# Attention's rows kept in SBUF, natural and reversed, with each batch's DFT between the next batch's tiles

## The chip, the cores and the metric

The kernel runs on one core of a Trainium2 chip. The metric is the device time of one execution in microseconds (us), median of the runs shown. The engines are TensorE (PE in the views, PEld its weight loads), VectorE (DVE), ScalarE (ACT), GpSimd (POOL) and SyncE (SP), which here issues DMAs. Each engine has its own queue, which it executes in order; semaphores order the queues among one another.

## The reference, cut to what matters

```
# q, k, v: [4, 8, 576, 64] fp32
scores = scale * (q @ k^T)          # scale = 1/8
mask   = (rel >= 0) & (rel < 64)    # each row sees itself and the 63 before
attn   = softmax(where(mask, scores, -1e9)); o = attn @ v
x = o as [4, 576, 512]
# moe
u  = x + real(fft(fft(x, axis=1), axis=2))
un = (u - mean) / sqrt(var + 1e-6)
x  = u + relu(un @ w_ch1) @ w_ch2          # 512 -> 2048 -> 512
# moe2
u  = x + mix over the 576 rows (576 -> 256 -> 576, relu)
out = u + relu(u @ w_ch1b) @ w_ch2b        # 512 -> 1536 -> 512
```

Only the real part of the DFT over rows and channels is wanted. It is computed from sums and differences of x with x reversed (row s with row 576 - s, channel c with channel 512 - c): a product with a table by sequence, then one with a table by channel.

## The kernel before, in words

Every fp32 matrix product is three products of operands split in a high and a low part (`product`, L619): high by high on L621, the mixed ones on L622 and L623. The high part is a rounding copy, the low part a subtraction.

**Attention.** A batch has 576 rows, that is tiles of 128, 128, 128, 128 and 64 rows, and there are 20 tiles. For each tile PE transposes q and k (`transpose_qk`, L629), multiplies them (`scores`, L641: per head, a block of 64 rows by its 128 keys), transposes the probabilities (`transpose_probs`, L654) and multiplies them with v (`values`, L664). ACT copies q and k out of PSUM (`copy_qk`, L856), copies v shifted by half a tile (`shift_values`, L863), and does one exp over 1024 columns, then one copy of the transposed probabilities (`probs`, L878). DVE adds the mask, takes the maximum and subtracts it (`softmax`, L1029), and divides by the row sum (`normalise`, L1043); the row sum comes out of the product with v, which has a column of ones. SP loads q, k and v (pieces of 64 numbers, 256 bytes) and stores the rows to DRAM as x_mid (`store_attention`, L321).

**DFT.** For each batch and each of three chunks of rows SP loads x_mid in natural order (`load_rows`, L354) and POOL gathers it reversed with an indirect DMA (`gather`, L516). POOL makes the even part (`even`, L546), DVE the odd part and the folds over channels (`odd`, L1013; `fold`, L1019). ACT and DVE split these in parts (`eo_high`, L913; `eo_low`, L1076), PE multiplies by the sequence table, ACT and DVE split the result y, PE multiplies by the channel table (`dft`, L705), ACT copies the sine half (L931) and DVE and POOL add the cosine and sine halves to the natural and the reversed rows (`add_dft`, L1081; `add_mirror`, L529). The rows go to DRAM as u_mid, stored by SP or scattered by POOL (`scatter`, L538).

**First MLP and after.** 18 blocks of rows pass through layernorm, transposes (`flip`, L732) and `mlp_products` (L745). Weights w1 and w2 are loaded in four parts each (`load_w1`, L292; `load_w2`, L298) and POOL splits them in 16 pieces each (`split_w1`, L496; `split_w2`, L501; instructions on L492 and L494). The second half, moe2, follows in the same manner.

The order on each engine is written out by hand. PE's order in attention is `attention` (L676) in a loop over batches; the DFT of batch 0 begins when the attention of batch 3 is done. POOL first splits the DFT's tables and then all 16 pieces of w1, which overlap attention; w2 follows behind the DFT.

## Time and profile before

| what | value |
|---|---|
| time, median of 3 runs | 992.86 us (991.96 to 994.24) |
| profiled execution, span | 991.4 us |
| PE busy over the span | 919.2 us, 93% |
| DVE busy | 364.7 us, 37% |
| ACT busy | 224.8 us, 23% |
| POOL busy | 196.7 us, 20% |
| DMA packets | 90434, of them 59212 under 512 bytes; 80.23 MB |

The span runs from the first to the last instruction of the profiled execution, which is 1.5 us under the median. Busy time is time in which an instruction of the engine was executing; it is an average over stages with different limits, so the views by stage say more than the table.

### The profile page before, as it was taken

To read this page: it belongs to the slowest core of one execution; us is meant where nothing else is said; L and a number is where in the kernel's file an instruction comes from. 1 tells how busy PE (TensorE), PEld (TensorE's weight loads), DVE (VectorE), ACT (ScalarE), POOL (GpSimd) and SP (SyncE) were. 2 spreads that over 40 slices of the span, in tenths; PEclk is the share of its full clock that TensorE was granted. 3 is DMA by queue.
4 is the path that set the end of the run, shared out by engine and by line. 5 is a ranking of instruction groups with operands and counts; after the bars stand their busy time and mean duration, and the time that the engine had idled before them with its cause. 6 is when DMAs were issued, how large, how long until landed. Compare 5 with 4: busy or idle time off the path is not lost.

```text
span 991.4 us, 14950 instructions
## 1 busy us (share of the span) xinstructions
PE 919.2 (93%) x5808; PEld 826.2 (83%) x5808; DVE 364.7 (37%) x626; ACT 224.8 (23%) x407; POOL 196.7 (20%) x204
## 2 busy tenths in 40 slices
PE   5777666789999999999999999999999999999997
PEld 4666566689999899999999998888999989999996
DVE  5898877862222222222222222452221212121211
ACT  4777722221111111111111111321111111111110
POOL 0964126789400000000000089000000000000000
PEclk8999977799999999999999999999999999999999
DMA  9999324361110010010100333673010101010000
GB/s 235 242 233 217 119 64 127 113 224 59 46 64 1 1 63 0 27 36 0 64 1 1 129 120 145 213 255 116 1 64 1 64 0 63 0 44 20 32 1 32
DMA packets 90434, 80.23 MB, mean 81 GB/s; under 512 B 59212, under 2 KB 62092, under 8 KB 90392
## 3 DMA queue, kind: packets, MB, share of 16 engines
q1 hardware_dynamic: 88856, 74.93, 25.9%
q0 software_dynamic: 1536, 4.72, 1.4%
q8 instruction: 29, 0.48, 0.2%
q14 instruction: 13, 0.11, 0.0%
HBM read 56.02 MB, written 23.61 MB: 80 GB/s over the span
## 4 chain that ended last, share of the span: by engine, by line
PE 78%; issue 5%; ACT 5%; DVE 4%; DMA 4%; POOL 2%; SPq 1%; DVEq 0%; ACTq 0%; POOLq 0%
PE ps L623 25%; PE ps L622 25%; PE ps L621 24%; DMA xB<-x_mid,mirror 2%; ACT sc L881 2%; PE ps L660 2%; PE ps L742 1%; PE ps L636 1%; ACT vo L871 1%; DVE eo L1025 1%; ACT vo L868 1%; DMA ubE<-u_out 1%; ACT kT L860 1%; ACT qT L860 1%; PE ps L672 0%
## 5 line engine op out<-in xcount | busy, mean ns | idle before, releaser
L1196 DVE SCALAR_TENSOR_TENSOR hl<-ps,hh 128x384 fp32r<-128x384 f32 x168 | 93.7, 558 | 453.7 <-ACT hh L948 453.7
L621 PE MATMUL ps<-unh,w1h 128*128 128x384 f32 x672 | 228.7, 340 | 0.8 <-DVE unl L1172 0.7
L623 PE MATMUL ps<-unh,w1l 128*128 128x384 f32 x672 | 226.2, 337 | 0.0
L622 PE MATMUL ps<-unl,w1h 128*128 128x384 f32 x672 | 225.5, 336 | 0.0
L948 ACT ACTIVATE hh<-ps 128x384 fp32r<-128x384 f32 x168 | 82.7, 492 | 539.7 <-PE ps L623 539.7
L623 PE MATMUL ps<-w2h,hl 128*128 128x512 f32 x504 | 199.2, 395 | 0.0
L622 PE MATMUL ps<-w2l,hh 128*128 128x512 f32 x504 | 198.9, 395 | 0.0
L621 PE MATMUL ps<-w2h,hh 128*128 128x512 f32 x504 | 195.9, 389 | 0.0
L621 PEld LDWEIGHTS ps<-unh,w1h 128*128 128x128 f32 x672 | 126.3, 188 | 7.0 <-DVE unl L1172 1.5
L622 PEld LDWEIGHTS ps<-unl,w1h 128*128 128x128 f32 x672 | 126.3, 188 | 5.4
L623 PEld LDWEIGHTS ps<-unh,w1l 128*128 128x128 f32 x672 | 126.1, 188 | 0.0
L623 PEld LDWEIGHTS ps<-w2h,hl 128*128 128x128 f32 x504 | 94.5, 188 | 20.1
L622 PEld LDWEIGHTS ps<-w2l,hh 128*128 128x128 f32 x504 | 94.5, 187 | 16.3
L621 PEld LDWEIGHTS ps<-w2h,hh 128*128 128x128 f32 x504 | 94.7, 188 | 15.4
L492 POOL CAST w1h<-w_raw 128x512 fp32r<-128x512 f32 x28 | 21.1, 753 | 322.8 <-DMA w_raw<-in_moe_w_ch 322.8
L1172 DVE TENSOR_TENSOR unl<-ps,unh 128x512 fp32r<-128x512 f32 x36 | 24.8, 690 | 61.5 <-ACT unh L831 61.5
L660 PE MATMUL ps<-ident,sc 128*128 128x128 f32 (+1 forms) x160 | 20.7, 273 | 26.4 <-ACT sc L881 26.4
L621 PE MATMUL ps<-seqh,eoh 128*128 128x290 f32 x60 | 23.6, 393 | 20.6 <-DVE eol L1078 17.8
L660 PEld LDWEIGHTS ps<-ident,sc 128*128 128x128 f32 (+1 forms) x160 | 16.7, 144 | 30.6 <-issue 30.6
L494 POOL TENSOR_TENSOR w1l<-w_raw,w1h 128x512 fp32r<-128x512 f32 x28 | 38.7, 1381 | 2.2
L831 ACT CAST unh<-ps 128x512 fp32r<-128x512 f32 x36 | 21.0, 586 | 69.3 <-PE ps L742 69.3
L494 POOL TENSOR_TENSOR w2l<-w_raw,w2h 128x512 fp32r<-128x512 f32 x28 | 36.2, 1291 | 2.2
(115 smaller groups left out, 1009.2 us busy)
## 6 DMA issues: line engine op xcount, KB each, us to landing
w_raw<-in_moe_w_ch SPq DMA_DIRECT2D x8, 1024.0 KB, 6.6
w_raw<-in_moe_w_ch SPq DMA_DIRECT2D x8, 768.0 KB, 4.6
xt<-x_out SPq DMA_DIRECT2D x20, 256.0 KB, 3.6
ub<-u_mid SPq DMA_DIRECT2D x6, 768.0 KB, 4.5
x_out<-ub SPq DMA_DIRECT2D x6, 768.0 KB, 3.6
q_in<-in_q SPq DMA_DIRECT2D x16, 256.0 KB, 5.7
k_in<-in_k SPq DMA_DIRECT2D x16, 256.0 KB, 4.7
v_in<-in_v SPq DMA_DIRECT2D x16, 256.0 KB, 3.8
```

What stands on the lines that cost most here:

```text
L492: pool.tensor_copy(hi, raw).then_inc(pool_step, 1)
L494: pool.tensor_tensor(lo, raw, hi.bitcast(F32), ALU.subtract).then_inc(done, 1)
L621: mm(out_, lhs[0], rhs[0], start=first, stop=False)
L622: mm(out_, lhs[0], rhs[1], start=False, stop=False)
L623: return mm(out_, lhs[1], rhs[0], start=False, stop=last)
L660: last = nc.tensor.transpose(ps[:, 2 + g // 4, P * (g % 4):P * (g % 4) + rows], sc[0:rows, t % 3, g, :], ident[0:rows, 0:rows])
L831: act.copy(unh[slot][:, :, P * s_:P * s_ + P], ps[:, bank, :].rearrange("p (a b) -> p a b", b=P))\
L860: last = act.copy(dst, ps[:, bank, :].rearrange("p (a b) -> p a b", b=P)[:, :, 0:rows])
L881: act.activation(sc[0:rows, t % 3, :, :], sc[0:rows, t % 3, :, :], ACT.Exp, scale=float(D) ** -0.5).then_inc(probs_ready, 1)
L948: act.activation(hh_[:, j % 2, :], ps[:, j % 4, 0:BLK], ACT.Relu).then_inc(m["h_hi"], 1)
L1172: tt(unl[slot][:, :, P * s_:P * s_ + P], ps[:, bank, :].rearrange("p (a b) -> p a b", b=P), unh[slot][:, :, P * s_:P * s_ + P].bitcast(F32 ...
L1196: nc.vector.scalar_tensor_tensor(hl_[:, j % 2, :], ps[:, j % 4, 0:BLK], 0.0, hh_[:, j % 2, :].bitcast(F32), ALU.max, ALU.subtract)\
```

## The change

Attention writes its rows to two SBUF buffers, xs[0] and xs[1], by turns of the batch. Tiles 0 and 1 of a batch hold rows 0 to 255 in natural order, tile 2 holds rows 256 to 320, and tiles 3 and 4 hold the other rows reversed, so that row s and row 576 - s stand on one partition. The store to x_mid, the loads and the gather are gone. To get reversed rows, q is copied reversed by ACT, and v is loaded in nine pieces of up to 128 rows (the keys that the blocks need, `A_KEYS`), some rows of it twice; the copies of v on ACT are gone. The masks are five instead of two.

The softmax no longer subtracts the maximum on DVE. The maximum goes negated into eight exps per tile, one for each head, as their bias, and each exp also gives its row sum; the scale moves into the copy of q. Transposes of q, of k and of the probabilities share PSUM banks 2 and 3; the values use bank 4; the DFT uses banks 5 to 7.

The DFT of a batch no longer has a stretch of its own. Its steps stand between the attention tiles of the next batch in the queues of PE, ACT, DVE and POOL; the DFT of the last batch stands alone behind the last tile. The layernorm of the first MLP block moves into the tiles of the last batch. Of the 32 pieces of w1 and w2, eight are split during attention and 24 after it. w1 lies in SBUF by groups of 128 columns and each group has a DMA of its own.

The diff, cut to its core (in the order SP, POOL, PE, ACT, DVE):

```diff
-KT = -(-(HALF + 1) // P)
-KC = HALF + 2
+KT = 3
+KC = HALF + 34
+K_ROWS = (P, P, 65)
+A_ROWS = (P, P, HALF + 33 - 2 * P, P, P)
+A_KEYS = ((-WIN, 0), (WIN, 2 * WIN), (193,), (321, 257), (449, 385))
...
-    x_mid_all = nc.dram_tensor("x_mid", [B + B * S, C], F32, kind="Internal").ap()
...
+            def load_v(n):
+
+                b, t = divmod(n, NT)
+                need(sp, att_ready, n - NT + 1)
+                for key in A_KEYS[t]:
+                    lo, hi = max(key, 0), min(key + P, S)
+                    sp.dma_start(v_in[key][lo - key:hi - key, :].rearrange("p (h d) -> p h d", d=D),
+                                 v[b, :, lo:hi, :].rearrange("h s d -> s h d")).then_inc(v_set[t], 16)
...
+            load_qk(0)
             sp.dma_start(mask[:, :, :], mask_d).then_inc(const_in, 16)
-            for t in range(1, NT + 1):
-                if t < NT:
-                    load_qk(0, t, False)
-                load_v(0, t - 1, False)
+            load_qk(1)
+            sp.wait_ge(cleared, 1)
+            load_v(0)
+            load_qk(2)
+            load_v(1)
+            load_qk(3)
+            load_v(2)
+            load_qk(4)
+            load_v(3)
+            load_qk(5)
+            load_qk(6)
+            load_v(4)
             sp.dma_start(mirror[:, :, :], mirror_d).then_inc(mirror_set, 16)
             sp.dma_start(seq_raw[:, :, :, :], dft_seq_d).then_inc(tables_in, 16)
             sp.dma_start(ch_raw[:, :, :], dft_ch_d).then_inc(tables_in, 16)
-            sp.wait_ge(cleared, 1)
-            sp.dma_start(x_mid_all[0:B, :], xB[0][0:B, KT - 1, :]).then_inc(mirror_set, 16)
-            def attention_io(i):
-                for t in range(NT + 2):
-                    if t < NT:
-                        load_qk(i + 1, t, True)
-                    if t >= 2:
-                        store_attention(i, t - 2)
-                        load_v(i + 1, t - 2, True)
-
-            load_w1(sp, w1a, NF1 // 4, 0)
-            load_w1(sp, w1a, NF1 // 4, 1)
-            for n in range(2, 4):
-                attention_io(n - 2)
+            for n in range(TILES - 1):
+                b, t = divmod(n, NT)
+                if b >= 2 and t == 0:
+                    store_u(b - 2, 0)
+                    store_u(b - 2, 1)
+                if b >= 2 and t == 1:
+                    store_u(b - 2, 2)
+                if n + 7 < TILES:
+                    load_qk(n + 7)
+                if NT <= n + 3 < TILES:
+                    load_v(n + 3)
+                if n == 3:
+                    load_w1(sp, w1a, NF1 // 4, 0)
+                    load_w2(sp, w2a, NF1 // 4, 0)
+                if n == 2 * NT + 3:
+                    wait_stored(0)
+                    load_block(sp, mC, u_mid, 0, 0)
...
+            def even(b, j):
+
+                x, half = xs[b % 2], C // 2 + 1
+                pool.wait_ge(xs_ready, b * NT + NT - j)
+                need(pool, y_ready, NU * b)
+                pool.tensor_tensor(eo[:, 0, j, :], x[:, j, :], x[:, NT - 1 - j, :], ALU.add).then_inc(even_sum, 1)
+                pool.wait_ge(even_sum, b * 2 + 2 - j)
+                pool.tensor_tensor(eo[:, 0, j, 1:half - 1], eo[:, 0, j, 1:half - 1], eo[:, 0, j, C - 1:half - 1:-1], ALU.add)\
+                    .then_inc(even_folded, 1)
...
+            split_w1(0, NF1 // 4, NF1 // 4)
+            split_w1(1, NF1 // 4, NF1 // 4)
+            pool.wait_ge(mirror_set, 16)
+            for b in range(B):
+                if b >= 1:
+                    even(b - 1, 0)
+                if b >= 2:
+                    add_mirror(b - 2, 1)
+                    scatter(b - 2, 1)
+                if b >= 1:
+                    split_w2(b - 1, NF1 // 4, 1)
+                    if b == 1:
+                        split_w1(2, NF1 // 4, NF1 // 4)
+                        split_w1(3, NF1 // 4, NF1 // 4)
+                    if b == LAST:
+                        split_w2(3, NF1 // 4, 1)
+                    if b < LAST:
+                        add_mirror(b - 1, 0)
+                        scatter(b - 1, 0)
+                even(b, 1)
+            even(LAST, 0)
+            for j in range(2):
+                add_mirror(LAST - 1, j)
+                scatter(LAST - 1, j)
+            pool.wait_ge(att_ready, TILES)
+            for j in range(4, 7):
+                split_w1(j, NF1 // 4, NF1 // 4)
+            for j in range(2):
+                add_mirror(LAST, j)
+                scatter(LAST, j)
...
+            def transpose_probs(n):
+                rows = A_ROWS[n % NT]
+                pe.wait_ge(probs_ready, n + 1)
+                for half, copied in enumerate((q_copied, k_copied)):
+                    pe.wait_ge(copied, min(n + 3, TILES))
+                    if n + 3 > TILES:
+                        pe.wait_ge(pT_copied, 2 * n - 1 + half)
+                    stand_alone(pe)
+                    for g in range(4):
+                        last = nc.tensor.transpose(ps[:, 2 + half, P * g:P * g + rows],
+                                                   sc[0:rows, n % 2, 4 * half + g, :], ident[0:rows, 0:rows])
...
+            transpose_qk(0)
+            scores(0)
+            transpose_qk(1)
+            transpose_qk(2)
+            for n in range(TILES - 1):
+                b, t = divmod(n, NT)
+                scores(n + 1)
+                if t == 2 and b >= 1:
+                    seq(b - 1, 1)
+                if t == 3 and b >= 1:
+                    seq(b - 1, 3)
+                if t == 4 and b >= 1:
+                    channels(b - 1, 0)
+                transpose_probs(n)
+                if n >= 1:
+                    values(n - 1)
+                if t == 0 and b >= 2:
+                    channels(b - 2, 2)
+                if t == 1 and b >= 1:
+                    seq(b - 1, 0)
+                if t == 2 and b >= 1:
+                    seq(b - 1, 2)
+                if t == 3 and b >= 1:
+                    seq(b - 1, 4)
+                if t == 4 and b >= 1:
+                    channels(b - 1, 1)
+                if n + 3 < TILES:
+                    transpose_qk(n + 3)
+            transpose_probs(TILES - 1)
+            values(TILES - 2)
+            channels(LAST - 1, 0)
+            values(TILES - 1)
+            channels(LAST - 1, 1)
+            channels(LAST - 1, 2)
...
+            def probs(n):
+                rows = A_ROWS[n % NT]
+                act.wait_ge(row_max, n + 1)
+                for g in range(H):
+                    last = act.activation(sc[0:rows, n % 2, g, :], sc[0:rows, n % 2, g, :], ACT.Exp,
+                                          bias=smax[0:rows, n % 4, g:g + 1], accum_out=rsum[0:rows, n % 4, g:g + 1])
+                last.then_inc(probs_ready, 1)
...
+            copy_qk(0)
+            copy_qk(1)
+            copy_qk(2)
+            probs(0)
+            for n in range(TILES - 1):
+                b, t = divmod(n, NT)
+                if t == 2 and b >= 1:
+                    y_high(b - 1, 1)
+                if t == 3 and b >= 1:
+                    y_high(b - 1, 3)
+                if t == 4 and b >= 1:
+                    z_sine(b - 1, 0)
+                if t == 0 and b >= 1:
+                    eo_high(b - 1, 1)
+                copy_probs(n)
+                probs(n + 1)
+                if t == 0 and b >= 2:
+                    z_sine(b - 2, 2)
+                if t == 0 and b >= 1:
+                    eo_high(b - 1, 0)
+                if t == 1 and b >= 1:
+                    y_high(b - 1, 0)
+                if t == 2 and b >= 1:
+                    y_high(b - 1, 2)
+                if t == 3 and b >= 1:
+                    y_high(b - 1, 4)
+                if t == 4:
+                    eo_high(b, 2)
+                    if b >= 1:
+                        z_sine(b - 1, 1)
+                if n + 3 < TILES:
+                    copy_qk(n + 3)
+            copy_probs(TILES - 1)
+            deviation(0, 0)
+            eo_high(LAST, 2)
+            eo_high(LAST, 1)
+            z_sine(LAST - 1, 0)
+            z_sine(LAST - 1, 1)
+            eo_high(LAST, 0)
+            z_sine(LAST - 1, 2)
+            flip_hi(act, mC, 0, 0, 0)
...
+            def softmax(n):
+
+                t = n % NT
+                rows, i = A_ROWS[t], n % 2
+                dve.wait_ge(scores_ready, n + 1)
+                need(dve, pT_ready, 2 * (n - 1))
+                m_ = mask[0:rows, t, :].unsqueeze(1).broadcast_to([rows, H, 2 * WIN])
+                tt(sc[0:rows, i, :, :], ps[0:rows, 0:2, :].rearrange("p a (g b) -> p (a g) b", b=P), m_, ALU.add)\
+                    .then_inc(scores_masked, 1)
+                dve.wait_ge(scores_masked, n + 1)
+                nc.vector.tensor_reduce(smax[0:rows, n % 4, :], sc[0:rows, i, :, :], AX_X, ALU.max, negate=True)\
+                    .then_inc(row_max, 1)
...
+            softmax(0)
+            for n in range(TILES - 1):
+                b, t = divmod(n, NT)
+                if t == 2 and b >= 1:
+                    y_low(b - 1, 0)
+                if t == 3 and b >= 1:
+                    y_low(b - 1, 2)
+                if t == 4 and b >= 1:
+                    y_low(b - 1, 4)
+                softmax(n + 1)
+                if t == 0 and b >= 1:
+                    eo_low(b - 1, 2)
+                    odd(b - 1, 1)
+                    if b >= 2:
+                        add_dft(b - 2, 1)
+                if t == 2 and b >= 1:
+                    y_low(b - 1, 1)
+                if t == 3 and b >= 1:
+                    y_low(b - 1, 3)
+                if n >= 1:
+                    normalise(n - 1)
+                if t == 0 and b >= 1:
+                    odd(b - 1, 0)
+                    eo_low(b - 1, 1)
+                    if b >= 2:
+                        add_dft(b - 2, 2)
+                if t == 1 and b >= 1:
+                    eo_low(b - 1, 0)
+                if t == 4 and b >= 1:
+                    add_dft(b - 1, 0)
+                if t == 4:
+                    fold_end(b)
+                if b == LAST and t in (1, 2, 3):
+                    prepare(0, 0, t - 1)
+            y_low(LAST - 1, 4)
+            prepare(0, 0, 3)
+            normalise(TILES - 2)
+            fold_end(LAST)
+            odd(LAST, 1)
+            prepare(0, 0, 5)
+            prepare(0, 0, 6)
+            prepare(0, 0, 7)
+            eo_low(LAST, 2)
+            eo_low(LAST, 1)
+            normalise(TILES - 1)
+            odd(LAST, 0)
+            add_dft(LAST - 1, 0)
+            add_dft(LAST - 1, 1)
+            eo_low(LAST, 0)
+            add_dft(LAST - 1, 2)
+            flip_lo(mC, 0, 0, 0)
+            normal(0, 0, 2)
+            flip_lo(mC, 0, 0, 1)
+            for n in range(NU):
+                y_low(LAST, n)
+            flip_lo(mC, 0, 0, 2)
             for j in range(KT):
+                add_dft(LAST, j)
```

## Rows read from the trace of the kernel before

**Rows 1.** Windows: stretch and length, busy us (instructions) by engine, granted clock, DMA.

```profile
13.00:129.50 116.50, 81.38 (x1488) 70.46 (x1488) 101.34 (x130) 81.84 (x119) 56.95 (x50) 0.95 0.84 203
129.50:211.70 82.20, 60.34 (x372) 56.64 (x372) 64.63 (x129) 21.04 (x47) 50.83 (x52) 0.82 0.35 111
211.70:991.40 779.70, 771.79 (x3900) 694.30 (x3900) 197.16 (x364) 118.12 (x234) 88.70 (x99) 1.00 0.17 58
```

**Rows 2.** Timeline of PE: start, duration, line, operation, idle before with its releaser.

```profile
211.75 0.44 PE L621 MATMUL ps<-unh,w1h 128*128 128x384 f32 x1 [0.68 <-DVE unl L1172]
```

**Rows 3.** Groups by shape, 0 to 130 us: count, busy us, mean ns, idle before.

```profile
L1040 DVE TENSOR_TENSOR sc<-sc,smax 128x1024 f32<-128x1024 f32 x16 | 22.1, 1383 | 0.5
L1036 DVE TENSOR_TENSOR sc<-ps,mask 128x1024 f32<-128x1024 f32 x16 | 19.6, 1224 | 10.9 <-PE ps L648 10.8
L1038 DVE TENSOR_REDUCE smax<-sc 128x8 f32<-128x1024 f32 x16 | 19.5, 1220 | 0.6
L881 ACT ACTIVATE sc<-sc 128x1024 f32<-128x1024 f32 x16 | 16.9, 1057 | 1.0 <-DVE sc L1040 0.6
L885 ACT COPY pT<-ps 128x1024 f32<-128x1024 f32 x16 | 16.2, 1012 | 21.3 <-PE ps L660 21.3
L871 ACT COPY vo<-v_in 64x512 f32<-64x512 f32 x20 | 12.3, 617 | 0.2
L1053 DVE TENSOR_TENSOR xs<-ps,rsum 128x512 f32<-128x512 f32 x16 | 11.1, 692 | 0.8
L860 ACT COPY kT<-ps 128x512 f32<-128x512 f32 x16 | 9.6, 599 | 0.0
```

**Rows 4.** Groups by shape, 129 to 212 us.

```profile
L554 POOL TENSOR_TENSOR eo<-xA,xB 128x512 f32<-128x512 f32 x9 | 13.5, 1514 | 2.9 <-DMA xB<-x_mid,mirror 1.6 <-issue 1.2
L1100 DVE TENSOR_TENSOR yl<-ps,yh 128x290 fp32r<-128x290 f32 x20 | 8.7, 452 | 4.6 <-ACT yh L922 2.4 <-issue 1.9
L1078 DVE TENSOR_TENSOR eol<-eo,eoh 128x514 fp32r<-128x514 f32 x12 | 8.1, 690 | 0.3
L922 ACT CAST yh<-ps 128x290 fp32r<-128x290 f32 x20 | 7.8, 402 | 18.2 <-PE ps L623 14.4 <-issue 3.7
L915 ACT CAST eoh<-eo 128x514 fp32r<-128x514 f32 x11 | 6.7, 622 | 27.7 <-DVE eo L1025 27.7
L1089 DVE TENSOR_TENSOR tq<-ps,qs 128x258 f32<-128x258 f32 x12 | 5.0, 417 | 1.1 <-ACT qs L931 1.1
L931 ACT COPY qs<-ps 128x256 f32<-128x256 f32 x12 | 4.4, 370 | 13.4 <-DVE tq L1090 8.2 <-PE ps L623 5.2
```

**Rows 5.** Timeline of PE: scores and transposes of a tile, products by sequence.

```profile
87.66 1.10 PE L648 MATMUL ps<-kT,qT 64*64 64x128 f32 x32
...
90.02 1.06 PE L660 MATMUL ps<-ident,sc 128*128 128x128 f32 x8 [1.25 <-ACT sc L881]
...
137.10 0.29 PE L621 MATMUL ps<-seqh,eoh 128*128 128x290 f32 x1
137.23 0.30 PE L622 MATMUL ps<-seql,eoh 128*128 128x290 f32 x1
```

**Rows 6.** DMA view, 10 to 20 us.

```profile
DMA packets 7593, 2.08 MB, mean 208 GB/s; under 512 B 7562, under 2 KB 7562, under 8 KB 7593
```

**Rows 7.** DMA issues, whole span: count, KB each, median us to landing where known.

```profile
v_in<-in_v SPq DMA_DIRECT2D x16, 256.0 KB, 3.8
v_in<-in_v SPq DMA_DIRECT2D x4, 128.0 KB, 3.1
u_mid<-xA SPq DMA_DIRECT2D x4, 66.0 KB
```

**Rows 8.** Timeline of POOL: first table split, first two w1 pieces.

```profile
25.66 0.67 POOL L492 CAST seqh<-seq_raw 128x580 fp32r<-128x580 f32 x1 [25.20 <-DMA ch_raw<-in_dft_ch]
...
39.73 0.61 POOL L492 CAST w1h<-w_raw 128x512 fp32r<-128x512 f32 x1
...
41.63 0.61 POOL L492 CAST w1h<-w_raw 128x512 fp32r<-128x512 f32 x1
```

More of the change, by code:

```diff
@@ L674, in values @@
                 last.then_inc(att_ready, 1)
-            def attention(i, t, ahead):
-                if t + 1 < NT or ahead:
-                    scores(*tile(i, t + 1))
-                if t == NT - 1 and not ahead:
-                    values(i, t - 1)
-                    transpose_probs(i, t)
-                    return
-                transpose_probs(*tile(i, t))
-                if t + 2 < NT or ahead:
-                    transpose_qk(*tile(i, t + 2))
-                values(i, t - 1)
@@ new lines, in probs, with copy_probs @@
+            def probs(n):
[5 more added lines that the diff above has]
+                last.then_inc(probs_ready, 1)
+            def copy_probs(n):
+                rows = A_ROWS[n % NT]
+                need(act, att_ready, n - 1)
+                for half in range(2):
+                    act.wait_ge(pT_ready, 2 * n + 1 + half)
+                    act.copy(pT[:, n % 2, 4 * half:4 * half + 4, 0:rows],
+                             ps[:, 2 + half, :].rearrange("p (g b) -> p g b", b=P)[:, :, 0:rows]).then_inc(pT_copied, 1)
```

778 lines of the change are left out of this document (312 added, 466 removed).

## The prediction

> **What bounds the kernel now.** I read the window table first. It cuts the span in three [rows 1]: attention to 129.5 us, with VectorE busy 101.34 of 116.50 us (87%) and no other engine near it; the DFT to 211.7, with no engine busy more than 79% (64.63 of 82.20, VectorE); then the two MLP stages, 779.7 us long with TensorE busy 771.79, which is 99%. The timeline gives the border [rows 2]: the first product of the first MLP starts at 211.75. The diff changes nothing behind that border but the layout of w1 (128 columns lie together) and where the later weights are split, so the MLP stretch stays 779.7 us unless a weight is late. The whole question is when that first product starts. What the view by groups gives is prices: attention [rows 3] and DFT [rows 4].
>
> The time is then MLP start + 779.7, and 1.5 more, by which the median (992.86) lies above the profiled span (991.4).
>
> **What goes.** The store of attention's rows, the loads natural and reversed, and the DFT's stretch of its own. Also VectorE's subtraction (1.38 a tile) and ScalarE's two copies of v (2 x 0.62) [rows 3]. By itself the interleave could take all but a tail off the 82.2 us.
>
> **The work of one batch, five tiles and one DFT.**
> ScalarE, per tile: two half copies of the transposed probabilities and the copies of q and k at 0.60 each [rows 3], 2.4. One exp of 1024 columns (1.06) becomes eight of 128 columns, each with a row sum. Nothing in the trace has a row sum. The copies of 512 and 1024 columns take 0.599 and 1.012 [rows 3], so a column costs 0.81 ns and an instruction 0.185 before its columns; eight of 128 are 8 x (0.185 + 0.104) = 2.3. Lower bound 1.6, if starts of small instructions overlap half; upper bound 3.9, if writing the sum costs another start each. I take 2.6, near the slope. Sum 5.0 a tile; today 1.06 + 1.01 + 2 x 0.60 + 2 x 0.62 = 4.5. The DFT adds three high parts at 0.62, five y at 0.40 and three sines at 0.37 [rows 4]: 5.0. Per batch 30.
> VectorE, per tile: mask 1.22, maximum 1.22, normalise 0.69, two small ones at 0.20 (an estimate from the 0.185 above): 3.5; today 4.9. The DFT adds two odd parts at 0.69 + 0.42, the last fold 1.0, three low parts at 0.69, five y at 0.45, twelve adds at 0.42 [rows 4]: 12.6. Per batch 30.
> TensorE: two groups of transposes at 1.06, scores 1.10, values as the scores 1.1 [rows 5]: 4.3 a tile. The DFT is 45 products by sequence, 0.13 each by the two starts [rows 5], with 322 columns for 290: 6.5; 45 by channel at 0.12 (256 columns): 5.6. Per batch 33. At the DFT stage's mean, 60.34 / 372 = 0.16 [rows 1], it would be 36.
> So three engines come out near 30 to 33, all in fixed orders that wait on one another. A bound from below is 33. Today's busiest engine fills 87% of its stretch [rows 1]: 33 / 0.87 = 38. Following the four queues through one batch gives 39: two tiles take 18.2, since the odd and low parts stand between two softmaxes, and the other three 7.8, 6.5 and 6.5. I take 38.5, or 7.7 a tile, for attention and DFT together, against 5.8 today for attention alone.
>
> **One load of 127 rows, and what stands behind it.** The new v_in[449] takes rows 449 to 575: 127 rows of 8 pieces of 256 B, 1016 packets. The ten microseconds from 10 on moved 7593 packets, nearly all under 512 B [rows 6], 21 ns a packet on each of 16 engines. Cheapest, the load spreads like one of 128 rows: 64 x 21 ns = 1.3 us. Dearest, one DMA engine moves it all: 1016 x 21 ns = 21.3 us. The rows nearest to it: loads and stores of 128 and 64 rows show a landing time, the stores of 33 rows show none [rows 7], so a count of rows that 16 doesn't divide is handled differently. I take the dear end. The Trainium skill, DMA: Bandwidth & Descriptors, section Why a DMA increments its semaphore by 16 and not by 1, says that a hardware-queued DMA takes the largest number of engines up to 16 that divides its slowest dimension; by that, 127 rows go to one engine and the sum is as here. No run here has such a load; were the rule wrong, the sum would be the rival A's below.
>
> It matters because of the queue. Every later load has a share on that engine, in order. Ahead of it stand six full pairs of q and k, a half pair, and v for four tiles: 1248 packets per engine, 26.2 us, with the mask and the start 29.4. The load then ends at 50.7; its partner 385 (1.3) and the DFT's tables (by their bytes about 4.6, waits between included) land near 58, where POOL today starts on them at 25.66 [rows 8]. POOL splits the tables in 14.1 us today (25.66 to 39.73 [rows 8]), 14.8 with 322 columns: 72.8. Then two w1 pieces, 1.9 each (39.73 to 41.63 [rows 8]): 76.6. Then even(0,1), 1.51 [rows 4] and, for its fold with half the columns and a start, 0.9: 79, with the hand-overs about 80. ScalarE's high part eo_high(0,1) waits for that sum at the start of iteration 5, **ahead** of copy_probs(5) and probs(6). ScalarE comes there after some 5.7 tiles at 5.8, 13 + 33 = 46, and stands until 80. Behind it stand the probabilities, their transposes on TensorE, the values, and VectorE's normalise; v is in by then. VectorE has the maximum of tile 6 done, and no more.
>
> **The sum.** ScalarE goes on at 80; 13 more tiles at 7.7 bring the last tile's row maximum to 182, with 2 for the first exps. Behind it comes the tail, which nothing covers. Its work on VectorE by the same prices: deviation and y 1.0, two normalises 2.2, fold and two odd parts 3.2, layernorm scale and three blocks 3.0, low parts 2.1, three adds of the batch before 5.0, two flips 2.0, y 2.3: 20 (partly in parallel with other engines, but in one order). Waits for exps, transposes, copies and values of tile 19: 6. The last batch's channels 5.6, with 2 to the first product. 34. MLP start 182 + 34 = **216**, 4 us later than now. Span 216 + 779.7 = 995.7, time **997**.
>
> **What is taken as hidden.** Twelve w1 and twelve w2 pieces are now split by POOL beside the first MLP. A pair is 3.8 us; TensorE uses a piece in 21 products of 0.20 (771.79 / 3900 [rows 1]), 4.2, with some 10 us of lead: hidden by the MLP; if not, each microsecond late costs one. The loads are many: v twice over makes 71,648 small packets for 55,296, 94 us of 16 engines for 73, beside about 180 us: hidden; uncovered +21. Stores and scatters move into the loop: SP waits there for the DFT of the batch before the last, and the loads of q and k seven tiles ahead queue behind it; at 7.7 a tile they have some 50 us of lead, and without it one tile, 8. Masks, zeroed rows and the scale folded into q's copy cost next to nothing beside waits for loads in the first 13 us; if uncovered, 2. Banks 2 and 3 shared by q, k and probabilities bind each tile's transposes to the copies of the one before; that is in the hand count.
>
> **The rivals.**
> A, the 127 rows go as 128 do. Tables land near 37; POOL's 14.8, 3.8 and 2.5 end at 58 to 60, and all behind moves up by 20: **977**. For it: no row shows the one-engine case. Against: the stores of 33 rows [rows 7]. It ends on the other side; the load decides from 17 us down, where its end costs less than the 4 us by which the sum is over.
> B, the queues fit better than I counted: 33 a batch, TensorE's own work, 6.6 a tile, saves 13 x 1.1 = 14, and 5 in the tail: **978**. For it: VectorE's load falls from 4.9 to 3.5 a tile and leaves TensorE the busiest, which waits little in the MLP. Against: three engines within 10%, each in order. With A it would be 958.
> C, the row sums cost a start each (3.9 for 2.6): 13 x 1.3 = 17 on a ScalarE that is then the fullest: **1015**. For it: nothing prices them. Against: ScalarE has 8 us of slack per batch.
> D, engine 0 of the DMA becomes the bound. With the 127 rows on it each batch gives it 2072 packets, 43.5 us, against 38.5: 5 a batch for three batches, 15: **1012**. For it: the same arithmetic. Against: loads run up to seven tiles ahead and attention stands for 34 us first.
>
> **Chances.** Forecast 0.34 (its own range 985 to 1008), A 0.16, B 0.24, C 0.14, D 0.12. Runs of this kernel spread by about 0.2%, 2 us, and that is the least that counts as a difference. Faster: A, B and the lower edge of the forecast, 0.46. Same 0.06. Slower: the rest, 0.48. Range 966 to 1020: A and B are inside, both together (958) outside; C and D inside up to the price of one more.
>
> **What would show it.** POOL's first cast of a table: near 58 if the load has one engine, near 37 if sixteen. ScalarE idle some 30 us between 46 and 80, released by POOL's even sum. A tile every 7.7 us behind it. First MLP product at 216, and from there as before, TensorE 99% busy with no wait for POOL's w1 or w2. The exp groups on ScalarE at 0.29 to 0.33 each. The clock: TensorE had 0.82 in the DFT's stretch, between its levels of 1.2 and 2.4 GHz, and 0.95 in attention, where it was fed more evenly [rows 1]; mixed, I expect about 0.9, with no term of its own. I am wrong if ScalarE passes eo_high(0,1) before 60, or if the steady tile is under 7.

## The result and the profile after

The changed kernel takes 1003.48 us (median of four runs, 1000.11 to 1008.12); the kernel before took 992.41 beside it. The ratio is 1.0115, with a 95% interval of 1.0083 to 1.0147: 1.2% slower, and slower was the forecast (997, range 966 to 1020). The profiled execution has a span of 998.3 us and is the fastest of the four.

The windows of the changed kernel, in the columns of [rows 1]:

```profile
52.00:72.00 20.00, 5.01 (x75) 4.04 (x73) 8.25 (x10) 1.16 (x4) 15.56 (x16) 0.67 1.07 234
...
113.00:155.00 42.00, 36.65 (x458) 31.47 (x457) 31.33 (x53) 29.43 (x113) 12.39 (x12) 0.91 0.54 133
...
179.00:218.60 39.60, 27.19 (x232) 23.37 (x230) 29.03 (x63) 13.36 (x38) 19.73 (x19) 0.91 0.60 180
218.60:998.00 779.40, 772.05 (x3902) 694.47 (x3900) 199.95 (x365) 118.50 (x235) 97.98 (x110) 1.00 0.16 54
```

The MLP stretch is what it was (779.7 us in [rows 1]). All of the difference between the two profiles lies ahead of 218.6. In 52 to 72 TensorE works 5 of 20 us and ScalarE 1.2; that is the predicted stop. From 113 to 155, one batch, TensorE is the busiest engine with 87%. Behind the last tile stand 39.6 us in which VectorE works 29.

The timeline shows the links of the stop: SP's issue of v for the fifth tile (two loads, 15.26 us), its issue of the first table and of w1, TensorE's transposes of q and k for tile 7 (tiles are counted from 0), POOL's first table split, its first w1 piece (with what ended the wait ahead of it), the fold of its even sum, ScalarE's eo_high(0,1), and on TensorE the first MLP product:

```profile
24.72 15.26 SPq L331 DMA_DIRECT2D v_in<-in_v  x2
...
41.07 0.43 SPq L358 DMA_DIRECT2D seq_raw<-in_dft_seq  x1
...
57.62 3.41 SPq L306 DMA_DIRECT2D w_raw<-in_moe_w_ch  x4
...
50.54 1.09 PE L611 MATMUL ps<-ident,q_in 128*128 128x128 f32 x4 [4.84 <-DMA k_in<-in_k]
...
48.08 0.72 POOL L482 CAST seqh<-seq_raw 128x644 fp32r<-128x644 f32 x1 [47.63 <-DMA ch_raw<-in_dft_ch]
...
65.79 0.61 POOL L482 CAST w1h<-w_raw 128x512 fp32r<-128x512 f32 x1 [3.88 <-DMA w_raw<-in_moe_w_ch]
...
70.93 0.72 POOL L503 TENSOR_TENSOR eo<-eo 128x255 f32<-128x255 f32 x1
...
71.74 0.62 ACT L914 CAST eoh<-eo 128x514 fp32r<-128x514 f32 x1 [18.64 <-POOL eo L503]
...
218.67 0.45 PE L591 MATMUL ps<-unh,w1h 128*128 128x384 f32 x1
```

POOL starts on the tables at 48.08 ([rows 8]: 25.66) and ScalarE goes on at 71.74, released by POOL's even sum, after 18.64 us of waiting. The first MLP product starts at 218.67 ([rows 2]: 211.75). The DMA view of the changed kernel, 28 to 38 us (GB/s in 40 slices, then all packets of the stretch), shows why SP stood:

```profile
GB/s 11 18 18 18 17 18 18 17 18 18 18 17 18 18 17 18 84 17 18 18 18 17 18 18 17 18 18 18 17 18 18 17 18 18 18 17 18 18 17 18
DMA packets 703, 0.20 MB, mean 20 GB/s; under 512 B 702, under 2 KB 702, under 8 KB 702
```

Some 18 GB/s flow, where [rows 6] had 208. 702 small packets in 10 us are 14.2 ns each, if they go one after another. The view does not give the engines singly; it reads as one DMA engine at work, which the first two experiments test. 1016 such packets are 14.4 us.

The maxima on VectorE (start, duration) of tiles 7, 12, 15, 16, 17 and 19:

```profile
77.72 1.22 DVE L1054 TENSOR_REDUCE smax<-sc 65x8 f32<-65x1024 f32 x1
...
120.06 1.22 DVE L1054 TENSOR_REDUCE smax<-sc 65x8 f32<-65x1024 f32 x1
...
140.54 1.22 DVE L1054 TENSOR_REDUCE smax<-sc 128x8 f32<-128x1024 f32 x1
...
150.46 1.22 DVE L1054 TENSOR_REDUCE smax<-sc 128x8 f32<-128x1024 f32 x1
...
162.68 1.22 DVE L1054 TENSOR_REDUCE smax<-sc 65x8 f32<-65x1024 f32 x1
...
177.82 1.22 DVE L1054 TENSOR_REDUCE smax<-sc 128x8 f32<-128x1024 f32 x1
```

A batch takes 42.6 us (120.06 to 162.68), and a tile behind the stop 8.34 (77.72 to 177.82, twelve tiles).

### The profile page after: what moved, and what is told of

Same layout as the page of the kernel before. It is cut to its first block, busy times and chain, and to the rows that moved or that the text cites. A ratio compares the mean times of both kernels' runs of the same rounds, so it can differ in the third digit from the quotient of the medians.

```text
span 998.3 us, 14854 instructions
## 1 busy us (share of the span) xinstructions
PE 928.0 (93%) x5744; PEld 828.5 (83%) x5744; DVE 335.3 (34%) x592; ACT 241.4 (24%) x688; POOL 171.4 (17%) x184
## 4 chain that ended last, share of the span: by engine, by line
PE 82%; DVE 5%; SPq 5%; issue 3%; DMA 3%; ACT 1%; DVEq 0%
PE ps L591 26%; PE ps L593 25%; PE ps L592 25%; SPq L331 2%; PE ps L747 2%; PE ps L633 2%; SPq L322 1%; PE ps L611 1%; PE ps L659 1%; DMA yd<-x_out 1%; DMA k_in<-in_k 1%; DMA u_out<-yd 1%; PE ps L646 1%; DVE sc L1051 1%; DMA ubE<-u_out 1%
## 5 line engine op out<-in xcount | busy, mean ns | idle before, releaser
L482 POOL CAST w1h<-w_raw 128x512 fp32r<-128x512 f32 x28 | 17.3, 619 | 297.9 <-DMA w_raw<-in_moe_w_ch 297.8
L891 ACT ACTIVATE sc<-sc,smax 128x128 f32<-128x128 f32 (+1 forms) x160 | 62.0, 393 | 2.3 <-DVE smax L1054 2.2
L611 PE MATMUL ps<-ident,q_in 128*128 128x128 f32 (+1 forms) x80 | 15.3, 325 | 27.7 <-issue 16.2
L591 PE MATMUL ps<-chh,yh 128*128 128x258 f32 (+5 forms) x60 | 20.2, 337 | 18.1 <-DVE tq L1117 18.1
L1051 DVE TENSOR_TENSOR sc<-ps,mask 128x1024 f32<-128x1024 f32 (+1 forms) x20 | 24.4, 1220 | 36.2 <-PE ps L633 36.1
L484 POOL TENSOR_TENSOR w1l<-w_raw,w1h 128x512 fp32r<-128x512 f32 x28 | 36.1, 1289 | 2.2
```

Of the source, the lines that this page charges most:

```text
L484: pool.tensor_tensor(lo, raw, hi.bitcast(F32), ALU.subtract).then_inc(done, 1)
L591: mm(out_, lhs[0], rhs[0], start=first, stop=False)
L611: last = nc.tensor.transpose(ps[:, 2 + half, P * pair:P * pair + rows], src[0:rows, t, 2 * pair:2 * pair + 2, :].rearrange("s h d -> s (h ...
L891: last = act.activation(sc[0:rows, n % 2, g, :], sc[0:rows, n % 2, g, :], ACT.Exp, bias=smax[0:rows, n % 4, g:g + 1], accum_out=rsum[0:row ...
L1051: tt(sc[0:rows, i, :, :], ps[0:rows, 0:2, :].rearrange("p a (g b) -> p (a g) b", b=P), m_, ALU.add)\
```

## The experiments

Unless said otherwise each is the changed kernel with one edit. The table gives, by timeline and windows, when ScalarE goes on behind the stop, the maxima of tiles 7, 12, 17 and 19, the first MLP product, the granted clock between the last maximum and that product, and the median time. All but the median come from the one profiled execution of each kernel, whose time lies up to 4.2 us from the median.

| kernel | goes on | 7 | 12 | 17 | 19 | product | clock | time |
|---|---|---|---|---|---|---|---|---|
| changed kernel | 71.7 | 77.7 | 120.1 | 162.7 | 177.8 | 218.7 | 0.91 | 1003.5 |
| split load | 61.1 | 67.4 | 111.7 | 153.7 | 167.8 | 210.8 | 0.84 | 993.2 |
| two such loads | 86.1 | 92.2 | 134.4 | 182.0 | 199.1 | 251.9 | 0.67 | 1032.2 |
| even sums first | 65.4 | 71.7 | 117.6 | 164.0 | 180.7 | 223.3 | 0.84 | 1003.9 |
| ScalarE's order | 72.3 | 75.1 | 120.6 | 162.2 | 180.2 | 229.0 | 0.71 | 1006.3 |
| no sums | 71.0 | 77.4 | 119.8 | 161.4 | 177.9 | 220.2 | 0.83 | 1005.6 |
| VectorE's order, loop | 72.4 | 78.4 | 121.6 | 167.0 | 180.3 | 227.8 | 0.74 | 1007.9 |
| order in the tail | 74.1 | 80.4 | 123.2 | 165.2 | 179.4 | 223.8 | 0.72 | 1004.7 |
| four edits | 53.4 | 59.4 | 105.1 | 147.7 | 163.8 | 201.1 | 0.91 | 984.8 |
| split and even first | 55.4 | 61.7 | 107.8 | 150.4 | 165.6 | 206.4 | 0.91 | 991.0 |
| the same, filled | 53.7 | 59.6 | 103.5 | 145.5 | 161.3 | 202.0 | 0.96 | 987.9 |
| one product | 71.8 | 78.1 | 119.8 | 159.8 | 175.6 | 214.7 | 0.86 | 996.7 |
| one product, no sums | 71.7 | 77.7 | 119.2 | 158.9 | 173.7 | 212.0 | 0.86 | 993.3 |

**The load split in 112 and 15 rows.**

```diff
-                for key in A_KEYS[t]:
-                    lo, hi = max(key, 0), min(key + P, S)
+                parts = [(key, max(key, 0), min(key + P, S)) for key in A_KEYS[t]]
+                if t == 4:
+                    parts = [(449, 449, 561), (449, 561, S), (385, 385, 513)]
+                for key, lo, hi in parts:
...
-                pe.wait_ge(v_set[t], 16 * len(A_KEYS[t]) * (b + 1))
+                pe.wait_ge(v_set[t], 16 * (len(A_KEYS[t]) + (t == 4)) * (b + 1))
```

> The load of v_in[449] is cut in 112 and 15 rows; nothing else changes. Theory 1 (127 rows go through one DMA engine, 14.2 ns a packet by the changed kernel's own DMA view; SP stands behind it, then the tables, then w1, then POOL's even sum, then ScalarE): SP's issue of that tile's v falls from 15.3 to about 3 us, POOL's first table cast from 48.1 to about 36, ScalarE goes on at about 58 instead of 71.7, the later batches keep their 42 us; time 13 lower, near 990. Rival (the load is also the bound of each later batch): the period falls too, to 38, and the time to 978 or less. Rival (the load is harmless, ScalarE's stop is set by POOL's splits whenever the tables come): 1003.

993.16 us, ratio to the kernel before 1.0012 (0.9989 to 1.0035): 10.3 less than the changed kernel. Its timeline, POOL's first table split, its first w1 piece, ScalarE's eo_high(0,1):

```profile
36.34 0.72 POOL L484 CAST seqh<-seq_raw 128x644 fp32r<-128x644 f32 x1 [35.88 <-DMA ch_raw<-in_dft_ch]
...
54.60 0.61 POOL L484 CAST w1h<-w_raw 128x512 fp32r<-128x512 f32 x1 [5.59 <-DMA w_raw<-in_moe_w_ch]
...
61.07 0.62 ACT L916 CAST eoh<-eo 128x514 fp32r<-128x514 f32 x1 [9.69 <-POOL eo L505]
```

SP's issue falls from 15.26 to 3.42 us and the tables come 11.7 us earlier, as theory 1 has it. ScalarE goes on 10.7 earlier, a little less, since POOL now waits 5.59 for w1 instead of 3.88. It still stands 9.69 us for POOL: the load was about half of the stop, and what POOL does behind it the rest. The batches keep their length (111.7 to 153.7 is 42.0), so the load cost the loop next to nothing.

**Two loads of 127 rows in each batch** (v_in[385] in 127 rows and 1).

```diff
+                    parts = [(449, 449, S), (385, 385, 512), (385, 512, 513)]
```

> v_in[385] is also loaded in two pieces, 127 rows and 1 row, so that each batch has two loads of 127 rows; nothing else changes. Theory 1: SP's issue in the first batch gets some 14 us longer, ScalarE goes on 14 later, near 86, time near 1018; more, up to 1040, if SP's extra 14 us in each later batch is no longer hidden. Rival (a load of 127 rows is harmless): 1003.

1032.18 us, ratio 1.0385 (1.0348 to 1.0422). SP's issue and ScalarE's eo_high(0,1):

```profile
24.62 30.32 SPq L333 DMA_DIRECT2D v_in<-in_v  x3
...
86.06 0.62 ACT L916 CAST eoh<-eo 128x514 fp32r<-128x514 f32 x1 [18.61 <-POOL eo L505]
```

SP's issue doubled from 15.26 to 30.32 and ScalarE goes on 14.3 later: the price of one such load at the stop, 10.7 when it is taken away and 14.3 when one is added. The time, 28.7 higher, is between the two numbers of the theory. The other 14 us: batches grow (134.4 to 182.0 is 47.6; TensorE waits there ahead of the products with v, without a releaser in the profile), and the tail takes 51.6 us at a clock of 0.67.

**POOL's even sums ahead of the first two w1 pieces.**

```diff
-            split_w1(0, NF1 // 4, NF1 // 4)
-            split_w1(1, NF1 // 4, NF1 // 4)
             pool.wait_ge(mirror_set, 16)
...
-                if b >= 1:
+                if b >= 2:
                     even(b - 1, 0)
...
                 even(b, 1)
+                if b == 0:
+                    even(0, 0)
+                    split_w1(0, NF1 // 4, NF1 // 4)
+                    split_w1(1, NF1 // 4, NF1 // 4)
```

> On POOL the even sums of batch 0 stand before the first two pieces of w1, not behind them. Theory 1, with POOL's queue as a link of the chain: ScalarE goes on 2 us behind the table splits, at 64 instead of 71.7; time 7 lower, near 996. Rival (the tables themselves, which the first DFT products need, hold everything anyway): under 2 us.

1003.92 us (ratio 1.0112, 1.0093 to 1.0132): no gain. Yet the link is there: ScalarE goes on at 65.4, 6.3 earlier, and tile 7 is 6.0 earlier. At tile 12 there are 2.5 left, at 17 it is 1.3 late. The windows of this kernel, in the columns of [rows 1], show where it went:

```profile
122.00:126.00 4.00, 4.00 (x44) 3.55 (x44) 1.75 (x3) 1.08 (x4) 0.00 (x0) 0.50 0.08 18
126.00:130.00 4.00, 4.00 (x46) 3.77 (x44) 1.96 (x4) 2.55 (x11) 0.00 (x0) 0.50 0.10 24
135.60:142.00 6.40, 6.40 (x85) 5.53 (x84) 3.74 (x7) 5.84 (x22) 0.00 (x0) 1.00 1.08 220
```

From 122 to 130 TensorE is without a pause and has half clock, 0.50; from 135.6 on it has 1.00. In the changed kernel a tile of this kind took 6.6 to 7.1 us; here the same tiles (12 to 14) took 8.4 and 9.6. The 3.5 us lost ahead of tile 12 look the same: from 75 to 84 this kernel has 0.71 and then 0.51, the changed kernel 1.00 from 76 to 92. So the gain was won and, by these windows of one execution each, given back to a clock that stayed low longer. The time has the rival's number (under 2 us), but not for its reason.

**ScalarE's eo_high(b, 1) behind the tile's copies and exps.**

```diff
-                if t == 0 and b >= 1:
-                    eo_high(b - 1, 1)
                 copy_probs(n)
...
                 if t == 0 and b >= 1:
+                    eo_high(b - 1, 1)
                     eo_high(b - 1, 0)
```

> On ScalarE eo_high of chunk 1 stands behind the tile's copies and exps, not before them. If ScalarE's order is what costs (the wait ahead of the copies holds TensorE and VectorE too): one more tile passes in the first stop and some 4 us come back in each of two later batches, time 6 to 16 lower, 987 to 997. Rival (VectorE's eo_low and odd parts, which need the same sums, hold the next tile as well): under 3 us.

1006.25 us, ratio 1.0120 (1.0060 to 1.0180). No gain. Tile 7 gains 2.6 us and from tile 12 on nothing is left. As the rival has it, VectorE stands there instead: at the stop its eo_low, which is ahead of the next tile's mask in its queue, waits 8.93 us for ScalarE's high part.

**Exps without their sums** (the sums are set to 1, so the division by the row sum is left out).

```diff
-                                          bias=smax[0:rows, n % 4, g:g + 1], accum_out=rsum[0:rows, n % 4, g:g + 1])
+                                          bias=smax[0:rows, n % 4, g:g + 1])
```

> The eight exps of a tile give no row sums (this kernel leaves the division by the sum out; the sums are set to 1). If ScalarE's eight sums, 0.19 us each by the changed kernel's timeline, are what a tile's time hangs on: 1.5 us a tile, 13 tiles behind the stop, and 2 in the tail; time 15 to 20 lower, near 985. If the tile hangs on the order of the queues and on TensorE (87% busy from 113 to 155 us) and ScalarE's 3.1 us of exps stand partly beside other work: 3 to 10 lower, 993 to 1000.

1005.64 us (ratio 1.0147, 1.0127 to 1.0167): no gain, and neither number of the expectation. The timeline of ScalarE in the changed kernel shows the first exp of a tile, the reading of its sum, the next exp, and the first instruction behind all eight; below it stand the eight exps of the same tile without sums, and the instruction behind them:

```profile
86.34 0.40 ACT L891 ACTIVATE sc<-sc,smax 128x128 f32<-128x128 f32 x1
86.65 0.19 ACT L891 ACTIVATION_READ_ACCUMULATOR sc<-sc,smax 128x1 f32 x1
86.74 0.39 ACT L891 ACTIVATE sc<-sc,smax 128x128 f32<-128x128 f32 x1
...
89.44 0.41 ACT L920 CAST yh<-ps 128x322 fp32r<-128x322 f32 x1
...
85.60 2.45 ACT L891 ACTIVATE sc<-sc,smax 128x128 f32<-128x128 f32 x8
87.96 0.41 ACT L920 CAST yh<-ps 128x322 fp32r<-128x322 f32 x1
```

Eight exps take 3.10 us with their sums (86.34 to 89.44), 0.39 each, and 2.36 without (85.60 to 87.96), 0.29 each. A reading is listed with 0.19 us but begins before its exp ends, so the sums cost 0.7 us a tile and not the 1.5 of the expectation. Leaving them out brought nothing: tiles 13 to 15 stand 6.6 apart, in the changed kernel 6.6 and 6.9.

**One product of three by sequence, alone and without sums** (leaves the two mixed products out, and in the second kernel the sums too).

```diff
-                    last = product(ps[0:size, bank_of(b, n), 0:KC], lhs, (seqh[rows, j, a, :], seql[rows, j, a, :]),
-                                   j == 2, j == 0)
+                    last = mm(ps[0:size, bank_of(b, n), 0:KC], lhs[0], seqh[rows, j, a, :],
+                              start=j == 2, stop=j == 0)
```

> The changed kernel with one product of high parts instead of three in the DFT by sequence (this leaves the two mixed products out): 1.8 us less on TensorE in each of three tiles of a batch. If TensorE alone sets those tiles (6.57 us without idle time): 5.0 a tile, and the time 12 to 16 lower with the tail's share of 4. If ScalarE, with 6.2 us of work a tile, stands right behind it: 6.2 a tile, the time 5 to 8 lower. If the queues' order sets them: tiles as they are, 4 lower from the tail alone.

> Both: one product by sequence and exps without sums (leaves out two products of three and the division by the row sums). If TensorE and ScalarE set the tile together, each hidden by the other alone: 4.8 to 5.2 a tile in three tiles of a batch, the time 14 to 20 below the changed kernel, more than the two alone together. If neither does: as one product alone.

996.69 us (ratio 1.0045, 1.0030 to 1.0061) and 993.32 (1.0010, 0.9993 to 1.0026): 6.8 and 10.2 below the changed kernel by the medians, 4.0 and 6.6 by the first MLP product of the profiled executions. One product alone left these tiles at 6.4: between the 6.2 of the case in which ScalarE stands right behind TensorE and no change. With both, maxima 13 to 15 on VectorE:

```profile
126.76 1.22 DVE L1055 TENSOR_REDUCE smax<-sc 128x8 f32<-128x1024 f32 x1
...
132.47 1.22 DVE L1055 TENSOR_REDUCE smax<-sc 128x8 f32<-128x1024 f32 x1
...
138.16 1.22 DVE L1055 TENSOR_REDUCE smax<-sc 128x8 f32<-128x1024 f32 x1
```

5.7 a tile, where either edit alone left 6.4 to 6.6. Windows from maximum 13 to maximum 15, in the columns of [rows 1], of the changed kernel, of one product alone and of both edits:

```profile
127.12:140.54 13.42, 13.42 (x186) 11.94 (x184) 8.49 (x14) 11.29 (x44) 0.00 (x0) 1.00 0.31 67
...
126.40:139.28 12.88, 11.27 (x165) 9.69 (x160) 8.41 (x14) 11.03 (x44) 0.00 (x0) 1.00 0.24 55
...
126.76:138.16 11.40, 11.40 (x169) 10.09 (x168) 8.41 (x14) 9.88 (x29) 0.00 (x0) 0.99 0.19 43
```

In the changed kernel TensorE works these tiles without a pause; that is why exps without sums alone could not shorten them. With one product it pauses 1.6 us in two tiles, and without the sums the pauses are gone too. So TensorE sets these tiles, with ScalarE right behind it, each hidden by the other. But 5.7 is not the 4.8 to 5.2 expected: TensorE has 1.1 us less a tile with one product (13.42 to 11.27 in two), not 1.8, and the time fell by 10 and not by 14. The border of two batches lost only 1.4: tile 15 to 17 is 20.8 with both edits and 22.1 without (140.54 to 162.68 above).

**VectorE's add_dft first at the border.**

```diff
-                    eo_low(b - 1, 2)
-                    odd(b - 1, 1)
                     if b >= 2:
                         add_dft(b - 2, 1)
+                    eo_low(b - 1, 2)
+                    odd(b - 1, 1)
```

> On VectorE, at the first tile of a batch, add_dft of chunk 1 of the batch before the last stands ahead of eo_low and odd, not behind them, so that TensorE's last channel products get their bank 1.8 us earlier. If TensorE's wait there (2.9 us, with half clock for some 8 us behind it) is what makes a batch 42 us and not 33 to 38: the two later batches 3 to 6 us shorter each, time 994 or less. Rival (VectorE's own stack of steps at this place is the length of it, whatever its order): under 2 us.

1007.92 us (ratio 1.0165, 1.0131 to 1.0198), not faster: batches of 43.2 and 45.4. The first number is refuted. The rival fits the changed kernel's windows, shown in the last section: from 150 to 162 VectorE works 11.2 of 12 us. In this kernel too TensorE has 0.50 behind the border (121 to 130), so the edit did not test a border without half clock.

**The order in the tail.**

```diff
             normalise(TILES - 2)
+            add_dft(LAST - 1, 0)
             fold_end(LAST)
...
             normalise(TILES - 1)
-            odd(LAST, 0)
-            add_dft(LAST - 1, 0)
             add_dft(LAST - 1, 1)
+            odd(LAST, 0)
...
+            z_sine(LAST - 1, 0)
             deviation(0, 0)
             eo_high(LAST, 2)
             eo_high(LAST, 1)
-            z_sine(LAST - 1, 0)
```

> Behind the last tile only: ScalarE's z_sine and VectorE's add_dft of chunk 0 of batch 2 stand directly behind the last but one normalise, add_dft of chunk 1 ahead of odd. If TensorE's wait of 7.7 us for that add, and VectorE's for it in turn, carry the tail: the tail falls from 39.6 to about 35 us, time 4 to 5 lower, near 999. Rival (VectorE's 29 us of listed steps set the tail, and TensorE's clock the rest): under 2 us.

1004.71 us (ratio 1.0112, 1.0081 to 1.0144): by its time no gain. But its tail, from the end of the last maximum to the product, took 43.2 us at a clock of 0.72, and the tail of the kernel with ScalarE's order 47.5 at 0.71. At 0.91 the tails of the changed kernel and of the kernel with the split load and even sums first took 39.6, and that of the kernel with four edits, which has this order, 36.1. Two pairs at like clocks say some 4 us (4.4 and 3.5), though in the first of them other edits differ too; the time of this kernel alone doesn't show it.

**Four edits: the split load, even sums first, both orders of VectorE** (that in the tail with ScalarE's z_sine, as above).

> The load in 112 and 15 rows, POOL's even sums ahead of the first w1 pieces, and both orders of VectorE together. By theory 1 with POOL's queue as a link, ScalarE goes on at 52 us instead of 71.7; taken alone that is 20, and with the two orders up to 10 more: 973 to 985. Rival (with the stop gone, attention runs into its loads or into half clock, and what is won ahead is lost in the loop): 990 or more.

984.82 us, ratio 0.9931 (0.9914 to 0.9947): 0.7% faster than the kernel before, clear of the spread, and at the upper edge of 973 to 985. The rival (990 or more) is refuted. ScalarE's eo_high(0,1) and the first MLP product:

```profile
53.40 0.62 ACT L918 CAST eoh<-eo 128x514 fp32r<-128x514 f32 x1 [3.49 <-DVE eo L1083]
...
201.13 0.45 PE L595 MATMUL ps<-unh,w1h 128*128 128x384 f32 x1
```

Of the stop 3.49 us of waiting are left, for VectorE and no longer for POOL. The product starts 17.5 earlier than in the changed kernel.

**The split load and the even sums first, alone, and with 28 unused matmuls** in TensorE's wait in the tail.

```diff
             values(TILES - 1)
+            pe.wait_ge(scores_masked, TILES)
+            for n in range(28):
+                mm(ps[:, 0, 0:KC], seqh[:, 0, 0, 0:P], seqh[:, 0, 0, :], start=True, stop=True)
             channels(LAST - 1, 1)
```

> The load in 112 and 15 rows and POOL's even sums ahead of the first w1 pieces, with the queue orders of VectorE and ScalarE as in the changed kernel. If the front stop alone made the gain of the kernel that has all edits (984.8): within 3 us of it, 982 to 988. If the two VectorE orders had a part in it: 990 or more.

> As the kernel with the split load and the even sums first, with 28 matmuls on TensorE that nothing uses, put where it otherwise stands idle 7 us in the tail (their results are overwritten). If the length of the tail hangs on the clock that TensorE is granted after that idle time (36 us at 0.91, 48 at 0.71 in the runs so far): clock of the tail 0.9 or more, 3 to 6 us lower than without them. Rival (VectorE's steps set the tail, and the clock only goes with it): no change, or 1 to 4 us longer.

Without them 991.01 us, ratio 0.9982 (0.9959 to 1.0006); with them 987.93, ratio 0.9985 (0.9954 to 1.0016): no difference. Twelve runs each spread over 14 to 16 us. The tail is 39.5 us with them and 39.6 without, as the rival had it, at a mean clock of 0.96 and 0.91 (the unused ones count in the first). They filled 4.42 us of a wait of 7.70 and left 3.38, and the product behind it takes 0.55 us, as without. TensorE's timeline:

```profile
178.99 0.55 PE L595 MATMUL ps<-chh,yh 128*128 128x258 f32 x1 [3.38 <-DVE tq L1124]
```

So the edit did not remove the low clock there; whether a wait filled to its end would stays open. The two edits alone are 6 us above the four, beyond the 982 to 988 of a gain from the front stop alone: a part of the gain is elsewhere. In the profiled executions the product is 5.3 us later, and 3.5 of that are the tail. VectorE's order in the loop shows no gain: the kernel with four edits is 3.7 us ahead at tile 10, before that order acts, and 2.8 at tiles 12 and 17. The other 1.8 us are not settled.

## Why the prediction was right, point by point

**The stop: mechanism right, price too high.** The chain held in its order: one load of 127 rows, the tables behind it, POOL's splits, the even sum, ScalarE ahead of its copies, and all else behind that. The runs with the load split and doubled, and the one with the even sums first, show it. The term was mis-sized: I put 21 ns on a packet, the price of [rows 6] with 16 engines busy; one engine alone needs 14.2, which makes 14.4 us for 21.3. So the tables came at 48 and not 58; most of the other 3 us is an earlier start, for the packets ahead of the load were through by 27, by the DMA view, and not by 29.4. One link was another than I had it: the tables did not stand in one engine's queue, SP itself stood 15.26 us on the issue and came to them only at 41.07. Behind them it issued q and k of tile 7, for which TensorE waited 4.84 us, and w1 at 57.6, for which POOL waited 3.88. So ScalarE came to eo_high(0,1) at 53.1, not 46, and went on at 71.7, not 80: it stood 18.6 us where I had 34. The Trainium skill's DMA: Bandwidth & Descriptors, section Why a DMA increments its semaphore by 16 and not by 1, gives 127 partitions to one engine; the 18 GB/s and the effect of 112 and 15 rows agree.

**The steady tile: too low.** I took 7.7 us, it was 8.34: 7.7 us more over twelve tiles. By the hand count two tiles at the border of a batch take 18.2 and the other three 20.8. The three were right (20.5, tiles 12 to 15). The two took 22.1. That is the step that failed. What the trace shows there stands in the last section: half clock behind a pause of TensorE, and steps of VectorE that take two or three times as long beside POOL. No run takes either away, so how the 3.9 us divide between them stays open. For VectorE the price was in the trace of the kernel before. The prediction put 0.42 us on each fold and on all twelve adds, from [rows 4]; those rows show it for the adds to tq alone. The fold of odd and even parts and one add to the rows, by shape, 129 to 212 us of the kernel before:

```profile
L1025 DVE TENSOR_TENSOR eo<-eo 128x255 f32<-128x255 f32 x18 | 10.0, 599 | 6.3 <-POOL eo L554 5.9
...
L1094 DVE TENSOR_TENSOR xA<-xA,tq 128x255 f32<-128x255 f32 x8 | 5.6, 695 | 0.0
```

Their means were 0.60 and 0.70 us there, not 0.42.

**The tail: too low.** 39.6 us from the end of the last maximum (179.04) to the first MLP product, for 34. I had 20 us of listed work on VectorE; the windows have 29. Some 5 of the 9 are longer steps by the groups of this stretch: five adds of 255 columns take 4.9 us where 0.42 each makes 2.1, and two folds 2.7 where it makes 0.8. The other 4 are two adds of the last batch, which the list did not have and which stand beside TensorE's last products.

**The sum.** 8.3 less in the stop, 7.7 more in the loop, 2.5 less for the first tile behind the stop (7.2 to the end of its maximum, where I had 7.7 and 2), 5.6 more in the tail: 218.7 for 216. The MLP term was right to 0.1. The time adds 1.8 between span and execution, and 3.4 because the profiled run is the fastest of the four. The forecast was near because its errors had both signs, and that was luck, for its sign too: it said that the load decides from 17 us down, and the load took 14.4. With that alone its sum would have been 990, faster than the kernel before. Slower came true since loop and tail together were 13.3 us longer than in the sum; the chances (slower 0.48, faster 0.46) had left this open.

**The hidden parts.** POOL's splits beside the MLP cost nothing: the MLP stretch has the same length and TensorE's busy time in it is 772.05, before 771.79. That the extra packets of v cost nothing is not shown; no run leaves them out.

**The rivals.** A (the load spreads) is refuted by the DMA view and by the split load. B (33 a batch) too: tiles 12 to 17 take 41.5 us or more in every kernel that does all the work. C (3.9 a tile for the exps, though its own terms make 3.8) is refuted: they took 3.1, nearer to my 2.6, and 0.39 each where I expected 0.29 to 0.33; leaving out the sums brought no time. D (the load bounds each batch) fell with the split: 42.0 for 42.6.

## What to carry to other kernels

The load of 127 rows was a serial load, at 18 GB/s, and held up all that was issued behind it; in 112 and 15 rows it was not. Look at the counts of rows of your loads and cut an odd one into a multiple of 16 and a rest, above all where tables and weights stand behind it in the queue. When steps of one stage are put between those of another, look for each wait that stands ahead of the other stage's work, and ask what fills its engine's queue behind it; here one wait on ScalarE carried 18.6 us. Price a step where it will run: the same fold took 0.42 us alone and 1.38 beside POOL. Where two engines both fill a tile, relief of one shows little: 0.1 and 0.3 us a tile for each alone, 1.0 for both (tiles 13 to 15).

## What the runs showed of the hardware

**TensorE's clock was low behind its pauses, and the time of a kernel's runs goes with it.** Windows of the changed kernel, around the border of a batch and in the tail, columns of [rows 1]:

```profile
150.00:154.00 4.00, 1.23 (x34) 1.01 (x32) 3.93 (x7) 0.63 (x2) 0.13 (x1) 1.00 0.02 4
154.00:158.00 4.00, 3.85 (x18) 3.23 (x19) 3.83 (x9) 4.00 (x19) 2.00 (x2) 0.55 0.56 145
158.00:162.00 4.00, 4.00 (x29) 3.35 (x29) 3.46 (x6) 1.88 (x5) 3.71 (x5) 0.60 0.31 65
162.00:166.00 4.00, 2.56 (x42) 2.06 (x40) 3.90 (x6) 3.15 (x13) 3.50 (x4) 1.00 0.32 102
187.80:195.50 7.70, 0.02 (x2) 0.00 (x0) 7.36 (x18) 0.89 (x2) 3.39 (x5) 0.77 0.52 131
195.50:199.00 3.50, 3.46 (x15) 3.23 (x15) 1.13 (x2) 0.00 (x0) 2.72 (x3) 0.53 0.20 75
```

From 150 to 154 TensorE works 1.23 us; from 154 to 162 it works almost without a pause (7.85 of 8 us) at a granted clock of 0.55 and 0.60, near the lower level of 1.2 GHz, and then has 1.00 again. In the tail it stands from 187.8 to 195.5 and has 0.53 behind that. No run took such a pause away whole, so this is read from the windows and not tested. The same kernel has it differently in each run: in the twelve runs with the split load and even sums first, the mean clock went from 0.962 to 0.980 and the time from 997.97 to 984.00 (correlation -0.89; it says that they go together, not which makes which). The kernel before had 0.975 to 0.981 and 990.66 to 994.35 in thirty runs. The interleaved kernels spread more; single edits of 5 us were hard to tell by time, and stages told more.

**VectorE waits for POOL.** The same fold of odd on VectorE, alone and beside POOL's even sum:

```profile
152.91 0.42 DVE L1079 TENSOR_TENSOR eo<-eo 128x255 f32<-128x255 f32 x1
...
156.60 1.38 DVE L1079 TENSOR_TENSOR eo<-eo 128x255 f32<-128x255 f32 x1
...
155.92 1.77 POOL L501 TENSOR_TENSOR eo<-xs 128x512 f32<-128x512 f32 x1 [5.79 <-DVE xs L1067]
```

0.42 us alone, 1.38 when POOL's sum of 155.92 to 157.69 runs: it ended 0.3 behind it. POOL is held up in turn: that sum took 1.77 us, where the same sum took 1.29 at 148.04. The Trainium skill's SBUF — State Buffer, section Who interferes with whom, says that a VectorE instruction with two inputs in SBUF contends with a GpSimd instruction that reads SBUF, since its second input comes through a shared read interface. The trace agrees: both instructions here are sums or differences of two inputs in SBUF. The prediction took 0.42 for all of these folds; in the changed kernel up to the first product their group has a mean of 0.94.
